# A hash-bucket attention and MLP kernel: its mask taken from the hash bits in place of bucket sums

**Profiler page.** The page is one execution under the profiler, slowest core; times in us unless marked ns, Lnnn a source line. Parts: engine busy times, 40 slices in busy tenths (PEclk is TensorE's granted clock), DMA queues, the critical chain, the costliest instruction groups (busy, mean ns, idle before and its releaser), DMA issues.

```text
span 728.4 us, 12436 instructions
## 1 busy us (share of the span) xinstructions
PE 708.9 (97%) x3908; PEld 634.3 (87%) x3908; DVE 388.0 (53%) x692; ACT 335.8 (46%) x737; POOL 202.7 (28%) x252
## 2 busy tenths in 40 slices
PE   7899999999999989999999999999999999999998
PEld 6788888888889879888888888888988998899987
DVE  5898888989889876563644744222311131112112
ACT  4687988889798963442333544131111111111110
POOL 2535474636547793000000354152000000000000
PEclk9999999999999999999999999999999999999999
DMA  8666768566674310000010042220300020001001
GB/s 178 151 157 141 173 136 202 125 165 155 140 179 105 83 27 6 1 1 6 0 63 1 0 149 79 69 86 30 130 0 1 1 86 0 0 0 44 1 0 45
DMA packets 59521, 53.10 MB, mean 73 GB/s; under 512 B 33888, under 2 KB 48736, under 8 KB 58528
## 3 DMA queue, kind: packets, MB, share of 16 engines
q1 hardware_dynamic: 57920, 52.29, 28.5%
q10 hardware_dynamic: 1568, 0.39, 0.3%
HBM read 23.57 MB, written 3.15 MB: 37 GB/s over the span
## 4 chain that ended last, share of the span: by engine, by line
PE 81%; DVE 6%; DMA 5%; POOL 3%; issue 2%; ACT 2%; SPq 1%; DVEq 0%; ACTq 0%; POOLq 0%
PE psum L711 74%; PE psum L727 6%; DMA chunks<-chunks 3%; DVE row_min L1321 2%; SPq L367 1%; DVE chunks L1277 1%; PE psum L938 1%; DMA chunks<-gx 1%; DMA x<-in_q_dram 1%; ACT chunks L1077 1%; DVE chunks L1285 1%; ACT chunks L1064 1%; DVE in_bucket L1310 1%; PE psum L803 0%; POOL chunks L521 0%
## 5 line engine op out<-in xcount | busy, mean ns | idle before, releaser
L711 PE MATMUL psum<-chunks 128*128 128x512 f32 (+2 forms) x1200 | 254.7, 360 | 1.7 <-ACT x L1111 0.8
L711 PEld LDWEIGHTS psum<-chunks 128*128 128x128 f32 x1200 | 211.3, 188 | 26.1 <-ACT x L1111 1.3
L1530 DVE SCALAR_TENSOR_TENSOR al<-psum,ah 128x384 fp32r<-128x384 f32 x64 | 35.7, 558 | 201.2 <-ACT ah L1255 201.2
L711 PE MATMUL psum<-uTh,chunks 128*128 128x384 f32 x512 | 141.6, 339 | 0.0
L1277 DVE TENSOR_TENSOR chunks<-psum,chunks 128x384 fp32r<-128x384 f32 x242 | 128.7, 547 | 21.1 <-ACT chunks L1064 18.8
L1255 ACT ACTIVATE ah<-psum 128x384 fp32r<-128x384 f32 x64 | 31.5, 492 | 221.4 <-PE psum L711 221.4
L711 PE MATMUL psum<-chunks,ah 128*128 128x512 f32 x384 | 121.9, 399 | 0.0
L521 POOL TENSOR_TENSOR chunks<-raw,chunks 128x512 f32 (+4 forms) x48 | 67.8, 1438 | 179.9 <-ACT chunks L1064 178.5
L727 PE MATMUL psum<-ident,x 128*128 128x128 f32 x660 | 107.3, 276 | 5.8 <-DVE chunks L1277 5.1
L711 PE MATMUL psum<-chunks,v_split 128*128 128x384 f32 x384 | 110.4, 369 | 2.7 <-ACT o_main L1064 0.9
L1064 ACT CAST chunks<-psum 128x384 fp32r<-128x384 f32 x192 | 92.3, 485 | 20.7 <-PE psum L727 19.6
(11 more groups left out here) (89 smaller groups left out, 591.5 us busy)
## 6 DMA issues: line engine op xcount, KB each, us to landing
chunks<-chunks SPq DMA_DIRECT2D x15, 576.0 KB, 4.7
raw<-in_moe_w_ch_dram SPq DMA_DIRECT2D x32, 256.0 KB, 2.9
chunks<-chunks SPq DMA_DIRECT2D x15, 384.0 KB, 6.1
vn<-in_v_dram SPq DMA_DIRECT2D x16, 192.0 KB, 3.7
out_dram<-res SPq DMA_DIRECT2D x12, 256.0 KB, 2.1
chunks<-chunks SPq DMA_DIRECT2D x15, 192.0 KB, 6.3
x<-in_q_dram SPq DMA_DIRECT2D x14, 192.0 KB, 2.9
chunks<-in_bucket SPq DMA_DIRECT2D x14, 192.0 KB, 3.8
```

The lines of the kernel that those rows point to most:

```text
L711: return nc.tensor.matmul(dst, a, b, start=start, stop=stop)
L1530: nc.vector.scalar_tensor_tensor(out=al[:, f % 2, :], in0=bank(f % 2, HALF), scalar=0.0, in1=ah[:, f % 2, :].bitcast(F32), op0=ALU.max, op ...
```

**Timings so far.**

| | before |
|---|---|
| time, median of 3 runs (lowest to highest) | 730.09 us (729.65 to 730.33) |
| the profiled execution: time, span | 730.19 us, 728.4 us |
| TensorE (PE) busy, weight loads (PEld) | 708.9 us (97%), 634.3 us (87%) |
| VectorE (DVE) busy | 388.0 us (53%) |
| ScalarE (ACT) busy | 335.8 us (46%) |
| GpSimd (POOL) busy | 202.7 us (28%) |
| DMA | 53.10 MB in 59521 packets |

**Task.**

```python
# q, k, v: (2, 8, 768, 64) f32; proj: (64, 6) f32
q_bits = (np.einsum('bhsd,dk->bhsk', q, proj) > 0).astype(np.int64)
k_bits = (np.einsum('bhsd,dk->bhsk', k, proj) > 0).astype(np.int64)
powers = 2 ** np.arange(n_bits)
mask = np.sum(q_bits * powers, -1)[:, :, :, None] == np.sum(k_bits * powers, -1)[:, :, None, :]
scores = np.where(mask, scale * q @ k.T, -1e9)
attn = np.exp(scores - max(scores)); attn = attn / (sum(attn) + 1e-9)
x = attn @ v                                # heads side by side: (2, 768, 512)
xk = mu_k * x + (1 - mu_k) * x_prev; xr = mu_r * x + (1 - mu_r) * x_prev
x = sigmoid(xr @ w_r) * (max(xk @ w_k, 0) ** 2 @ w_v)
u = x + V.T @ (U.T @ x);  out = u + max(u @ w_ch1, 0) @ w_ch2
```

**Patch.** The 64 one-hot rows and 64 penalty rows of a head become 12 rows each: for every bit one row for either sign, made by one VectorE pass straight from the product with the projection (`bit_rows`), to which the projection is laid out with both signs. The two bucket matmul stages and the four VectorE passes of the buckets are gone, the second accumulating score matmul has 76 rows of depth in place of 128, and the mask is moved as 12 rows. A penalty is now present once per bit that differs, and a row of queries in which no key shares the bucket is treated apart: a small VectorE instruction per score tile (`exp_inputs`) makes scale and bias of the exponential from the minimum. GpSimd builds other constants, among them the signed projection. In the last pair GpSimd's split of the last weights stands behind the attention's work, with a wait of its own in the first MLP block. In the first pair the four prepared transposes of pair 1 use four banks, the fourth of them the bank of the attention's output.

```diff
-        in_bucket = sb(a_only, "in_bucket", [P, S], F32R)
...
+        proj_signed = sb(a_only, "proj_signed", [P, BR])
+        proj_part = sb(a_only, "proj_part", [P, 2, BR], F32R)
+        row_min = sb(a_only, "row_min", [P, 6, 2])
+        exp_args = sb(a_only, "exp_args", [P, 6, 2])
...
         FIRST_PREP = (6, 7, 0, 1)
+        NEXT_PREP = RING + (OTB,)
         FIRST_BITS = (4, 5)
-        FIRST_MASKS = ((0, 0, 2), (0, 1, 6), (1, 0, 4), (1, 1, 6))
+        FIRST_MASKS = ((0, 0), (0, 1), (1, 0), (1, 1))
...
-        EXTRA = {-4: ("prep", 0), -3: ("prep", 1), -1: ("prep", 2), 0: ("prep", 3), 2: ("bits", 0), 4: ("bits", 1),
-                 6: ("bucket", 0), 8: ("bucket", 1), 9: ("bucket", 2)}
+        EXTRA = {-4: ("prep", 0), -3: ("prep", 1), -1: ("prep", 2), 0: ("prep", 3), 4: ("bits", 0), 8: ("bits", 1)}
 
 
         INVERSE_AT = {0: (0, 0), 1: (0, 1), 2: (0, 2), 5: (1, 0), 6: (1, 1), 7: (1, 2)}
         INVERSE_READ = (3, 8)
-
-
-        BUCKET_COLS = [[(0, 0, BANK)], [(0, BANK, S), (1, 0, S - BANK)], [(1, S - BANK, S)]]
...
             if first:
-                return prep_lo, 4 + (4, 2, 3)[k % len(RING)]
+                return prep_lo, 4 + (1, 2, 3)[k % len(RING)]
...
-                rows = slice(64 * h, 64 * h + 64)
                 for dst, src in (
-                        (qk[h][64:128, QHB, :], in_bucket[rows, :]),
-                        (qk[h][64:128, KLB, :], out_of_bucket[rows, :])):
+                        (qk[h][64:KB, QHB, :], bits[32 * h:32 * h + BR, :]),
+                        (qk[h][64:KB, KLB, :], bits[64 + 32 * h:64 + 32 * h + BR, :])):
                     move(dst, src).then_inc(masks_moved[h], 16)
...
-                sp.wait_ge(bucket_done, 3 * p)
+                sp.wait_ge(bits_done, 2 * p)
...
-            own(nc.gpsimd.memset(bit_weight[:], 0.0))
...
-            nc.gpsimd.tensor_tensor(bucket_sum.rearrange("p c (h n) -> p (c h) n", h=2),
-                                    bit_weight[:].unsqueeze(2).to_broadcast([P, 4, NBUCKETS]),
-                                    ones[:].unsqueeze(2).to_broadcast([P, 4, NBUCKETS]),
-                                    ALU.mult).then_inc(consts_made, 1)
-            nc.gpsimd.tensor_tensor(bucket_sum_0, bit_weight[:, 0:4:2].unsqueeze(2).to_broadcast([P, 2, P]),
-                                    ones[:].unsqueeze(2).to_broadcast([P, 2, P]), ALU.mult).then_inc(consts_made, 1)
+            own(nc.gpsimd.memset(bit_sign[:], -1.0))
+            own(nc.gpsimd.memset(bit_value[:], 1.0))
+            own(nc.gpsimd.memset(bit_value[64:128, :], PENALTY))
+            own(nc.gpsimd.memset(bit_limit[:], 0.0))
+            own(nc.gpsimd.memset(bit_limit[0:64, :], -TINY))
+            for at, fill in ((0, 0.0), (32, 0.0), (64, -TINY), (96, -TINY)):
+                own(nc.gpsimd.affine_select(out=bit_limit[at:at + 32, :], in_=bit_limit[at:at + 32, :],
+                                            compare_op=ALU.is_ge, fill=fill, base=-NB,
+                                            pattern=[[0, 1]], channel_multiplier=1))
+            nc.gpsimd.memset(row_min[:, :, 0:1], -1.0).then_inc(consts_made, 1)
+            pool.wait_ge(proj_loaded, 32)
+            nc.gpsimd.tensor_tensor(proj_signed[:, 0:NB], proj_in[:], bit_sign[:].to_broadcast([P, NB]),
+                                    ALU.mult).then_inc(proj_signs, 1)
+            nc.gpsimd.tensor_tensor(proj_signed[:, NB:BR], proj_in[:], ones[:].to_broadcast([P, NB]),
+                                    ALU.mult).then_inc(proj_signs, 1)
...
-                if first:
-                    pool.wait_ge(den_done, 3)
+                if first or last:
+                    pool.wait_ge(den_done, 4 * p + 3)
...
+            split_b_weights(PAIRS - 1, base + 3 * (PAIRS - 1) + 2)
...
-
-            def bucket_products(p, i, dst):
-
-                pe.wait_ge(bits_done, 2 * (p + 1))
-                at = 0
-                for side, c0, c1 in BUCKET_COLS[i]:
-                    last = mm(bank(dst)[:, at:at + c1 - c0], bucket_sum[:, side], bits[:, c0:c1], True, True)
-                    at += c1 - c0
-                last.then_inc(bucket_ready, 1)
-
-            def first_bucket_products(n):
-
-                h, side, at = FIRST_MASKS[n]
-                dst = bank_pair(at)
-                if n == 0:
-                    pe.wait_ge(bits_done, 2)
-                    pe.wait_ge(consts_made, 3)
-                if n == 3:
-                    pe.wait_ge(first_masks, 2)
-                sums = bucket_sum if h else bucket_sum_0
-                for c0, c1 in ((0, BANK), (BANK, S)):
-                    last = mm(dst[:, c0:c1], sums[:, side], bits[:, c0:c1], True, True)
-                last.then_inc(first_bucket, 1)
...
+                    depth = P if start else KB
                     for c0, c1 in ((0, BANK), (BANK, S)):
-                        last = mm(dst[:, c0:c1], qk[h][:, qs, rows], qk[h][:, ks, c0:c1], start, not start)
+                        last = mm(dst[:, c0:c1], qk[h][0:depth, qs, rows], qk[h][0:depth, ks, c0:c1], start, not start)
...
+                    if isinstance(p, int) and p == 0 and u == 0:
+                        pe.wait_ge(prep_lo, 8)
...
             pe.wait_ge(first_low, 2)
-            keep_clock(10, 0)
+            keep_clock(12, 0)
             score_tile(0, 0)
-            first_bucket_products(3)
             score_tile(0, 1)
-            pe.wait_ge(first_masks, 3)
-            prep(1, 0, RING[0])
-            prep(1, 1, RING[1])
             pe.wait_ge(first_masks, 4)
+            prep(1, 0, NEXT_PREP[0])
+            prep(1, 1, NEXT_PREP[1])
             score_tile(0, 2)
-            prep(1, 2, RING[2])
+            prep(1, 2, NEXT_PREP[2])
             score_tile(0, 3)
-            pe.wait_ge(prep_lo, 5)
-            prep(1, 3, RING[0])
+            prep(1, 3, NEXT_PREP[3])
...
+                    if first:
+                        pe.wait_ge(w_split, f + 1)
...
-                act.wait_ge(min_done, NQ * p + n + 1)
+                act.wait_ge(args_done, NQ * p + n + 1)
 
                 wait(act, t_ready, NS * p + 6 * (n // HT) - 6)
                 wait(act, den_done, 4 * p + n // HT - 1)
-                nc.scalar.activation(prob[:, slot, :], score[n % 2], ACT.Exp, bias=row_min[:, slot:slot + 1], scale=-1.0,
+                nc.scalar.activation(prob[:, slot, :], score[n % 2], ACT.Exp, bias=exp_args[:, slot, 1:2],
+                                     scale=exp_args[:, slot, 0:1],
...
-                for side, sign in enumerate((-1.0, 1.0)):
+                for side in range(2):
                     at = 64 * side + 32 * h
-                    nc.scalar.activation(proj_split[rows, :, side, at:at + NB], proj_part[rows], ACT.Copy,
-                                         scale=sign).then_inc(proj_ready, 1)
+                    to(proj_split[rows, :, side, at:at + BR], proj_part[rows]).then_inc(proj_ready, 1)
...
-                prep_high(1, n, RING[n % 3])
+                prep_high(1, n, NEXT_PREP[n])
...
-                nc.vector.tensor_scalar(bits[:, HALF * i:HALF * (i + 1)], bank(src, HALF), 0.0, None,
-                                        ALU.is_gt).then_inc(bits_done, 1)
-
-            def bucket_rows(p, i, src):
-
-                dve.wait_ge(bucket_ready, 3 * (p - 1) + i + 1)
-                if i == 0:
+                if i == 0 and not (isinstance(p, int) and p == 1):
                     for h in range(2):
-                        if isinstance(p, int) and p == 1:
-                            dve.wait_ge(first_bucket, 4)
-                        else:
-                            wait(dve, masks_moved[h], MASKS * (p - 1))
-                at = 0
-                for side, c0, c1 in BUCKET_COLS[i]:
-                    x = bank(src)[:, at:at + c1 - c0]
-                    if side == 0:
-                        last = nc.vector.tensor_scalar(in_bucket[:, c0:c1], x, bucket_of_row[:], None, ALU.is_equal)
-                    else:
-                        last = nc.vector.tensor_scalar(out_of_bucket[:, c0:c1], x, bucket_of_row[:], PENALTY,
-                                                       ALU.not_equal, ALU.mult)
-                    at += c1 - c0
-                last.then_inc(bucket_done, 1)
+                        dve.wait_ge(masks_moved[h], MASKS * (p - 1))
+                nc.vector.tensor_scalar(bits[:, HALF * i:HALF * (i + 1)], bank(src, HALF), bit_limit[:], bit_value[:],
+                                        ALU.is_le, ALU.mult).then_inc(bits_done, 1)
 
             def tile_min(p, n):
                 slot = n % 6
                 dve.wait_ge(s_ready, NQ * p + n + 1)
+                nc.vector.tensor_reduce(row_min[:, slot, 1:2], score[n % 2], AX_X, ALU.min).then_inc(min_done, 1)
+
+            def exp_inputs(p, n):
+
+                slot = n % 6
+                dve.wait_ge(min_done, NQ * p + n + 1)
                 wait(dve, exp_done, NQ * p + n - 5)
```

(102 more changed lines are left out.)

**Outcome.** Run time went up by 1.7%.

| | before | after |
|---|---|---|
| time, median of 4 runs each (lowest to highest) | 729.87 us (729.41 to 730.33) | 742.01 us (741.37 to 742.52) |
| ratio, 95% interval | | 1.0167 (1.0154 to 1.0181) |
| the profiled execution: time, span | 730.19 us, 728.4 us | 741.37 us, 739.6 us |
| VectorE (DVE) busy | 388.0 us | 409.0 us |
| TensorE (PE) busy | 708.9 us | 708.2 us |

The change made the kernel slower by 12.1 us, 1.7%.

What follows compares the result with a forecast made beforehand. TensorE's work and its few waits for VectorE were taken to set the attention's pace; 6.3 + 2.2 + 1.5 - 1 = 9 us gained gave 721.0 us, range 716.0 to 727.0.

Steps and rivals of the forecast that it cites:

- twelve small instructions come: VectorE, per pair: twelve added instructions cost about 2.4 us, as much as the removed bucket passes free, so no gain.
- I charge 1 us in all: Attention: each exponential starts some 0.2 us later, mostly hidden by the two score buffers; loss of 1 us in all.
- The way to be slower: VectorE's queue: the small instruction delays TensorE by 0.2 us in each of 96 tiles, giving 740 us; slower had chance 0.08.
- the three gains: Attention: 6.3 us from bucket work removed in the pairs, 2.2 us at the start, 1.5 us at the end.
- 2.2 were counted: Attention's start: no bucket stage between bits and masks, and the fourth bank removes most of a 1.59 us wait; 2.2 us.
- the bucket stage: TensorE, seven prepared pairs: bucket matmuls and half a 0.48 us wait go, about 0.9 us per pair, 6.3 us.
- the moved split: Attention's end: GpSimd hands on sooner what VectorE and TensorE waited for, 1.26 us in one place; gain 1.5 us.
- The rest, said to stay: The MLP, behind the attention's first 272 us or so: its time was forecast to stay.

**Why the prediction was wrong.**

The prediction said 721.0 us, faster; the kernel takes 742.01 and is slower. The main cause: the small VectorE instruction that now stands before each exponential reads two tensors from SBUF, and whenever GpSimd was in the middle of an instruction it was held until that ended. With one of its two inputs taken from PSUM, and the same two values computed, the kernel took 724.21 us: the holding costs 17.8 us.

- **The step that failed** is "twelve small instructions come, each at least the 0.16 us of a reciprocal and nearer 0.2 us with its handover ... So VectorE gains nothing". The prediction priced the instruction by its own length and put the wait for GpSimd at nothing. The median is indeed 0.161 us, but 38 of the 96 were held, up to 1.684 us, each to the end of a GpSimd instruction, and the sum is 38.6 us in place of the 19 that 96 x 0.2 would be. The reciprocal was the wrong stand-in: it has one input. In the changed kernel the reciprocal of 137.63 us ran in 0.17 us while GpSimd split weights, and the small instruction right behind it took 1.68 us.
- **"I charge 1 us in all" for the later exponentials.** With the instruction and the exponential's scale left out the kernel took 720.42 us, so the whole is 742.01 - 720.42 = 21.6 us. Besides the holding's 17.8, the instruction that isn't held costs 3.8 us with the exponential's scale (724.21 against 720.42 us), so even without the holding the term was too small by 2.8 us. Of the exponential's own 0.09 us nothing arrives: with the input from PSUM and a constant scale the time was 724.01.
- **The way to be slower was named, with the wrong mechanism.** "If it delays TensorE by 0.2 us in each of 96 tiles, 19 us are lost" gave 740 us. That this is near 742 is luck: an instruction of 0.22 us in each tile that isn't held costs 3.8 us with the exponential's scale. The loss isn't even: a steady pair of 33.14 us has holds of 1.68 and 1.31 us beside the weights' split and some small ones, and with the input from PSUM it takes 30.67.
- **The gains were right in their sum, in part by luck.** Without the instruction the kernel takes 720.42 us, 9.3 below before (forecast: 10.0 for the three gains). In the two profiled executions it is 9.7, and the traces show where. At the start, the thirteenth exponential begins at 42.84 us in place of 45.80, 3.0 us sooner, where 2.2 were counted. From there to the ninety-fourth exponential it is 203.86 us in place of 210.15, 6.3 us, as counted for the bucket stage, but not as seven pairs of 0.9: the five steady pairs gain 5.8 together (most take 30.22 in place of 31.42 us), and what follows gains 0.5 in all. From the ninety-fourth exponential to the first MLP product's activation it is 15.38 us in place of 16.92, 1.5 us as counted for the moved split; the changed kernel itself has 15.32. The rest, said to stay, is 1.1 us longer in this execution; the runs of this kernel differ by up to 2.2. The changed kernel's start gave its gain back: two small instructions at 22.48 and 25.22 us were held for 1.38 and 1.64 us, and its thirteenth exponential starts at 47.74.

**What could have been seen beforehand.** In its last pair the trace of before has VectorE subtractions with two SBUF inputs, and one of them stands beside the weights' split; here it is in VectorE's timeline with the one behind it, and the GpSimd instruction in GpSimd's:

```profile
264.99 2.63 DVE L1277 TENSOR_TENSOR chunks<-xf,chunks 128x384 fp32r<-128x384 f32 x1
267.54 0.54 DVE L1277 TENSOR_TENSOR chunks<-psum,chunks 128x384 fp32r<-128x384 f32 x1
```

```profile
264.84 2.36 POOL L521 TENSOR_TENSOR chunks<-raw,chunks 128x1024 fp32r<-128x1024 f32 x1
```

It ended 0.4 us after the GpSimd instruction; where nothing holds it, such a subtraction takes 0.55 us. The same trace also tells the inputs from the form of the instruction: of the same subtraction with one input in PSUM, 131 started while GpSimd worked and none took over 0.56 us; with both inputs in SBUF six started so; each ended 0.4 us after the running GpSimd instruction and took 0.71 to 2.63 us. TensorE's wait of 1.26 us near the attention's end, which the prediction counted as a gain of moving the split, followed from this hold: the mechanism that the moved split escapes in one place is the one that the small instruction met 38 times. The Trainium skill says so in "SBUF — State Buffer", section "Who interferes with whom": a VectorE instruction with two SBUF inputs contends with a GpSimd instruction that reads SBUF, one with at most one SBUF input (outside the two-port modes) does not. These runs agree: with two inputs 38 of the 45 that started while GpSimd worked were held, with one none of 49.

**What stays open.** The moved split and the fourth bank weren't undone each by itself; their shares of the start and the end are read from the traces. Nor is it shown why the pairs behind the five steady ones gain so little from the bucket stage that fell out. In the kernel before, the instruction costs 7.9 us even when it isn't held, about twice the 3.8 of the changed kernel; that the bucket passes' load on VectorE makes the difference is argued, not shown. The instruction with the constant in PSUM takes 0.219 us in place of the unheld 0.161, so 17.8 us is the holding less a little of its own.

**What to carry to other kernels.**

Before a VectorE instruction is added beside a busy GpSimd, count its SBUF tensor inputs: with two of them it can wait for the rest of the instruction that GpSimd is running, and one that writes two elements per partition lasted 1.7 us. Take one input from PSUM or as a per-partition scalar, as the kernel of 724.21 us does with both, and price such an instruction by the mean and the longest of an instruction with the same inputs in the trace, not by a short one of another form. Where a group's mean is far above its median, compare the ends of its long members with the other engines' ends.

**What the runs showed of the hardware.**

- A VectorE instruction with two SBUF tensor inputs that started while GpSimd worked on a tensor instruction ended within 0.02 us of that instruction's end, 38 times of 45; the other seven started in its last 0.15 us and took 0.16 to 0.17 us. It was held until the end of the running instruction only, not of the next one, which followed at once. Where it started first, by as little as 5 ns, it took its 0.16 us.
- A scalar read per partition from SBUF doesn't count as such an input: with it, one SBUF tensor and one PSUM tensor the instruction was never held.
- A per-partition scale costs the exponential of 128x768 0.09 us (998 against 908 ns).
- Rows saved nothing: the first masks of 12 rows take 1.075 us each on VectorE, those of 64 rows took 1.02 to 1.03 (the new ones read two per-partition scalars in place of one), and the score matmuls of 512 columns have a median of 395 ns with 76 rows of depth and 393 ns with 128.
